# Experts' rows stored as 16-bit halves, turned by the DMA and put together by GpSimd; routing groups of 7, 7 and 10 tiles

**Profile.** The page is one execution under the profiler, slowest core; times in us unless marked ns, Lnnn a source line. Parts: engine busy times, 40 slices in busy tenths (PEclk is TensorE's granted clock), DMA queues, the critical chain, the costliest instruction groups (busy, mean ns, idle before and its releaser), DMA issues.

```text
span 1032.8 us, 15250 instructions
## 1 busy us (share of the span) xinstructions
PE 997.1 (97%) x6386; PEld 888.0 (86%) x6386; DVE 442.1 (43%) x876; ACT 340.4 (33%) x624; POOL 259.9 (25%) x158
## 2 busy tenths in 40 slices
PE   4999978999999999999999999999999999999998
PEld 3887767989999999999999998888888888888887
DVE  6899966513222232222322226534434344344332
ACT  6776622312222222221222224433333333333322
POOL 1004751600770614316070632301102011010000
PEclk9999998999999999999999999999999999999999
DMA  8998634431442331414142232201101011010000
GB/s 327 404 415 306 232 109 159 178 135 54 135 153 103 111 111 50 152 45 149 50 145 78 84 121 82 62 1 62 31 31 47 16 49 44 0 62 0 31 1 31
DMA packets 33483, 112.52 MB, mean 109 GB/s; under 512 B 4352, under 2 KB 17792, under 8 KB 28672
## 3 DMA queue, kind: packets, MB, share of 16 engines
q0 software_dynamic: 10032, 60.56, 16.6%
q1 hardware_dynamic: 23376, 50.91, 14.0%
HBM read 76.86 MB, written 34.60 MB: 108 GB/s over the span
## 4 chain that ended last, share of the span: by engine, by line
PE 84%; DMA 1%; issue 0%; DVE 0%; ACT 0%; POOL 0%; SPq 0%; ACTq 0%
PE bank L1071 21%; PE bank L1098 19%; PE bank L1125 19%; PE bank L1137 19%; PE bank L1051 2%; PE bank L1094 1%; PE bank L1093 1%; PE bank L1112 1%; DMA xg<-expert_rows 0%; DMA expert_rows<-x_all,row_b 0%; PE bank L1009 0%; DVE dx_lo L1711 0%; POOL expert_rows L520 0%; DVE slots L1719 0%; PE bank L984 0%
## 5 line engine op out<-in xcount | busy, mean ns | idle before, releaser
L1516 DVE SCALAR_TENSOR_TENSOR g_lo<-bank,g_hi 128x384 fp32r<-128x384 f32 x128 | 71.4, 557 | 315.9 <-ACT g_hi L731 315.9
L1098 PE MATMUL bank<-slots,g_hi 128*128 128x384 f32 x768 | 196.3, 336 | 0.0
L1137 PE MATMUL bank<-g_hi,slots 128*128 128x512 f32 x576 | 192.7, 389 | 0.0
L731 ACT ACTIVATE g_hi<-bank 128x448 fp32r<-128x448 f32 (+1 forms) x128 | 66.4, 519 | 353.9 <-PE bank L1094 184.1
L1071 PE MATMUL bank<-dx_hi,slots 128*128 128x448 f32 (+1 forms) x768 | 172.0, 359 | 1.5 <-issue 1.2
L1125 PE MATMUL bank<-dx_hi,slots 128*128 128x512 f32 x576 | 148.5, 393 | 0.6 <-DVE dx_lo L1711 0.6
L1071 PEld LDWEIGHTS bank<-dx_hi,slots 128*128 128x128 f32 x768 | 136.6, 189 | 8.1 <-issue 1.3
L1098 PEld LDWEIGHTS bank<-slots,g_hi 128*128 128x128 f32 x768 | 139.4, 188 | 2.5 <-issue 0.3
L1098 PE MATMUL bank<-slots,g_lo 128*128 128x384 f32 x384 | 128.9, 336 | 0.0
L1137 PEld LDWEIGHTS bank<-g_hi,slots 128*128 128x128 f32 x576 | 108.1, 188 | 22.5
L1125 PEld LDWEIGHTS bank<-dx_hi,slots 128*128 128x128 f32 x576 | 106.5, 188 | 22.1 <-issue 0.9
(11 more groups left out here) (142 smaller groups left out, 1112.7 us busy)
## 6 DMA issues: line engine op xcount, KB each, us to landing
raw_w<-w_all POOLq DMA_DIRECT2D x20, 1536.0 KB, 6.8
qk<-qk_t SPq DMA_DIRECT2D x11, 1024.0 KB, 9.5
expert_rows<-raw_w POOLq DMA_DIRECT2D x6, 1536.0 KB, 10.7
xg<-expert_rows SPq DMA_DIRECT2D x16, 576.0 KB, 4.2
expert_outs<-d_out SPq DMA_DIRECT2D x48, 192.0 KB, 1.9
vt<-v_pad SPq DMA_DIRECT2D x12, 512.0 KB, 10.2
ft<-f_t SPq DMA_DIRECT2D x11, 512.0 KB, 7.3
out<-d_out SPq DMA_DIRECT2D x18, 256.0 KB, 2.1
```

The costliest lines, as they stand in the source:

```text
L731: nc.scalar.activation(g_hi[:, s % 2, 0:n], pDH[s % 2][:, 0:n], ACT.Relu).then_inc(m_hhi, 1)
L1098: done = mm(pD[j][:, 0:D], g_part[:, s % 2, first:first + P], w_part, start=c == 0 and q == 0, stop=c == FK - 1 and q == 2)
L1137: done = mm(pD[j][:, :], slots[:, at:at + P], g_part[:, s % 2, :], start=c == 0 and n == 0, stop=c == FC - 1 and n == 2)
L1516: done = vec.scalar_tensor_tensor(g_lo[:, s % 2, 0:whole], pDH[s % 2][:, 0:whole], 0.0, g_hi[:, s % 2, 0:whole].bitcast(F32), ALU.max, ALU ...
```

**Old kernel.**

- time, median of 3: 1036.25 us (1035.16 to 1036.97)
- profiled execution, its own time: 1034.57 us
- span of its profile: 1032.8 us
- TensorE (PE) busy: 997.1 us, 97%
- VectorE (DVE) busy: 442.1 us, 43%
- ScalarE (ACT) busy: 340.4 us, 33%
- GpSimd (POOL) busy: 259.9 us, 25%
- DMA, mean over the span: 109 GB/s
- mean granted TensorE clock: 0.99 of full

**Reference program.**

```python
def _attn_ref(q, k, v, f_logit):                  # B, H, S, D = 4, 8, 768, 48
    f = 1.0 / (1.0 + np.exp(-f_logit))
    for t in range(S):
        state = f[:, :, t, :, None] * state + np.einsum('bhd,bhe->bhde', k[:, :, t], v[:, :, t])
        y[:, :, t] = np.einsum('bhd,bhde->bhe', q[:, :, t], state)
    return y

def _moe_ref(x, w_gate, w_noise, noise, w1, w2):  # x 3072 x 384, w1 8 x 384 x 1024, w2 8 x 1024 x 384
    noisy_logits = x @ w_gate + np.log1p(np.exp(x @ w_noise)) * noise
    top2 = np.argpartition(-noisy_logits, 2, axis=1)[:, :2]
...
    for e in range(E):
        for k in range(2):
            mask = top2[:, k] == e
            h = np.maximum(x[mask] @ w1[e], 0.0)
            out[mask] += top2_w[mask, k, None] * (h @ w2[e])
    return out

def _moe2_ref(x, w_in, w_out):                    # w_in 384 x 2048, w_out 2048 x 384
    h = x @ w_in
    g = h - np.tanh(h)
    return (g @ w_out).astype(np.float32)
```

**Change tried.** The rows in DRAM keep their bytes but not their order: a row of 384 float32 values is stored as 384 high 16-bit halves, then 384 low ones. ScalarE's copy of a tile from PSUM is made in two instructions for that, one for each half. The load of a part is one transposing DMA of 16-bit elements, so that the columns arrive with a channel per partition, and GpSimd puts the halves together in six copies a part (put_together). ScalarE and VectorE split from SBUF, three slices of 128 channels a part, in steps 3 to 5 of the part before. The transposes of TensorE and their PSUM traffic are gone. The rows' columns lie in x_cols, in room that th and g32 or the output tiles hold at other times. The routing groups become 7, 7 and 10 tiles, and the first two parts need the first two groups (14 tiles). The rare branches, which this input doesn't take, are changed to match.

```diff
 UT = 2
 NU = NT // UT
 F_RING, QK_RING, V_RING = 3, 4, 3
-GROUPS = (6, 6, 4, 8)
+GROUPS = (7, 7, 10)
 GROUP_AT = [sum(GROUPS[:i]) for i in range(len(GROUPS) + 1)]
 LAST = len(GROUPS) - 1
-FIRST_AT = {7: (0,), 13: (1,), 17: (2,)}
-SECOND_AT = {8: (0,), 14: (1,), 18: (2,)}
-RANKS_AT = {10: (0,), 16: (1,), 19: (2,)}
-PLACES_AT = {10: (0,), 16: (1,), 20: (2,)}
-ROWS_AT = {11: (0,), 16: (1,), 20: (2,)}
+FIRST_AT = {7: (0,), 14: (1,)}
+SECOND_AT = {8: (0,), 15: (1,)}
+RANKS_AT = {10: (0,), 16: (1,)}
+PLACES_AT = {10: (0,), 17: (1,)}
+ROWS_AT = {11: (0,), 18: (1,)}
 FLAG_AT = 22
 FIRST_W_HIGH = {16: (0,), 18: (1,), 19: (2,), 20: (3,)}
-FIRST_W_LOW = {21: (0,), 22: (1,), 23: (2,)}
+FIRST_W_LOW = {20: (0,), 21: (1,), 22: (2,), 23: (3,)}
 SECOND_W = {2: (0,), 3: (1,), 4: (2,), 5: (3, 4), 6: (5,), 7: (6, 7)}
-ROWS_WITHIN = 2
-EARLY = 2
-PACE = {(0, 0): 12, (0, 2): 13, (0, 4): 14, (1, 0): 17, (1, 2): 18, (1, 4): 19, (2, 0): 21, (2, 2): 22}
+EARLY = 1
+PACE = {(0, 0): 12, (0, 2): 13, (0, 4): 14, (0, 6): 15}
 GROUP = max(GROUPS)
 assert GROUP_AT[-1] == NT
 E, F = 8, 1024
...
 PARTS = [(e, *room) for room in ROOMS for e in range(2)] + [(e, *room) for e in range(2, E) for room in ROOMS]
 EARLY_PARTS = 2
 EARLY_STEPS = EARLY_PARTS * FK
-SECOND_ROWS_AT = 2
+TURN_AT = 3
 LAST_PART = len(PARTS) - 1
 M_STEPS = len(PARTS) * FK
 
...
 
 
 def build(nc, qkv, f, f_t, qk_t, v_pad, noise, w_route, w_all, consts, out):
-    expert_rows = nc.dram_tensor("expert_rows", (ROWS, D), F32, kind="Internal").ap()
+    expert_rows = nc.dram_tensor("expert_rows", (ROWS, 2 * D), U16, kind="Internal").ap()
     expert_outs = nc.dram_tensor("expert_outs", (ROWS, D), F32, kind="Internal").ap()
 
     ctx = ExitStack()
...
         g_hi = sb("g_hi", [P, 2, TB], F32R)
         g_lo = sb("g_lo", [P, 2, TB], F32R)
         half_sum = sb("half_sum", [P, D])
+        th, g32 = [turning[:, i * 2 * TB:(i + 1) * 2 * TB].rearrange("p (i c) -> p i c", i=2) for i in range(2)]
+
+        def turned(i):
+
+            n = PARTS[i][2]
+            words = xg[:, i % 2, :, :].rearrange("p j d -> p (j d)").bitcast(U16)
+            return words[:, 0:2 * DK * n].rearrange("p (g c) -> p g c", c=n)
+
+        def x_cols(i):
+
+            n = PARTS[i][2]
+            room = d_out[:, :, :].rearrange("p j d -> p (j d)") if i < EARLY_PARTS else turning[:, :]
+            return room[:, 0:DK * n].rearrange("p (k c) -> p k c", k=DK)
+
+        def x_words(i):
+            room = x_cols(i).rearrange("p k c -> p (k c)").bitcast(U16)
+            return room.rearrange("p (k c w) -> p k c w", k=DK, w=2)
         ya = sb("ya", [P, 2, D])
         yb = sb("yb", [P, 2, D])
         ymix = sb("ymix", [P, 2, D])
...
 
             def load_rows(i):
                 e, off, n = PARTS[i]
-                whole, row = n // P * P, e * CAP + off
-                sp.dma_start(xg[:, i % 2, 0:whole // P, :],
-                             expert_rows[row:row + whole, :].rearrange("(j p) d -> p j d", p=P)
-                             ).then_inc(xg_in[i % 2], 16)
-                if n > whole:
-                    sp.dma_start(xg[0:n - whole, i % 2, whole // P, :], expert_rows[row + whole:row + n, :]
-                                 ).then_inc(xg_in[i % 2], 16)
+                row = e * CAP + off
+                sp.dma_start(turned(i), expert_rows[row:row + n, :], transpose=True).then_inc(xg_in[i % 2], 16)
 
             sp.wait_ge(scattered, 2 * GROUP_AT[EARLY + 1] * 16)
             sp.wait_ge(q_scaled, NU)
...
                 row = n * P * ZERO_ROWS
                 rows = min(ZERO_ROWS, (CLEARED - row) // P)
                 pool.dma_start(expert_rows[row:row + rows * P, :].rearrange("(p j) d -> p (j d)", p=P),
-                               raw_w[:, 1, 0:rows * D]).then_inc(zeroed, 16)
+                               raw_w[:, 1, 0:rows * D].bitcast(U16)).then_inc(zeroed, 16)
 
             def scatter(q, n):
                 pool.wait_ge(rows_ready, 2 * n + 2)
...
                         of = GROUP_AT[q] + t
                         nc.gpsimd.indirect_dma_start(
                             out=expert_rows, out_offset=bass.IndirectOffsetOnAxis(ap=rows[:, of:of + 1], axis=0),
-                            in_=x_all[:, of, :], in_offset=None).then_inc(
+                            in_=x_all[:, of, :, :].rearrange("p h d -> p (h d)"), in_offset=None).then_inc(
                                 scattered_again if n > LAST else scattered if q <= EARLY else scattered_late, 16)
 
             pool.wait_ge(zeros_ready, 1)
...
             load(0, 1)
             for q in range(LAST):
                 scatter(q, q)
-            for i in range(EARLY_PARTS):
-                pool.wait_ge(xg_in[i], 32)
+            def put_together(i):
+
+                pool.wait_ge(xg_in[i % 2], 16 * (i // 2 + 1))
+                if i not in (0, EARLY_PARTS):
+                    pool.wait_ge(m_xlo, DK * i)
+                for k in range(DK):
+                    for half in range(2):
+                        done = nc.gpsimd.tensor_copy(x_words(i)[:, k, :, half], turned(i)[:, (1 - half) * DK + k, :])
+                    done.then_inc(m_x, 1)
+
+            put_together(0)
             for j in range(2):
                 pool.wait_ge(first_split, 2 * j + 2)
                 load(1, j)
+            put_together(1)
             scatter(LAST, LAST)
             for j in range(2):
                 pool.wait_ge(second_split, 4 * j + 4)
...
                     pool.wait_ge(w_split, (e - 2) * 2 + (j + 1))
                     load(e + 1, j)
 
-            for e in range(2, E + 1):
-                pool.wait_ge(m_y_ps, M_FIRST[parts_to(e - 2)])
-                for j in range(2):
-                    split(e, e % 2, j)
+            for i in range(EARLY_PARTS, EARLY_PARTS + 2):
+                put_together(i)
+            for i in range(EARLY_PARTS, len(PARTS)):
+                if i + 2 < len(PARTS):
+                    put_together(i + 2)
+                e = PARTS[i][0] + 2
+                if e <= E and i + 1 == parts_to(e - 2):
+                    pool.wait_ge(m_y_ps, M_FIRST[i + 1])
+                    for j in range(2):
+                        split(e, e % 2, j)
 
             def gather(t, rows_of):
                 if t >= 2:
...
 
             def keep_x(i):
                 act.wait_ge(x_ps, i + 1)
-                nc.scalar.activation(x_all[:, i, :].rearrange("p (h d) -> p h d", h=H),
-                                     pX[:, :].rearrange("p (h d) -> p h d", h=H)[:, :, 0:HD], ACT.Copy
-                                     ).then_inc(x_ready, 1)
+                words = pX[:, :].bitcast(U16).rearrange("p (h d w) -> p h d w", h=H, w=2)
+                for half in range(2):
+                    done = nc.scalar.activation(x_all[:, i, half, :].rearrange("p (h d) -> p h d", h=H),
+                                                words[:, :, 0:HD, 1 - half], ACT.Copy)
+                done.then_inc(x_ready, 1)
 
             def gate_rows(i):
                 act.wait_ge(gT_ps, i + 1)
...
                 for n in FIRST_W_HIGH.get(i, ()):
                     first_w_high(n)
                 if i == NT - 1:
-                    for j in range(ROWS_WITHIN):
-                        m_x_high(0, j)
+                    for k in range(DK):
+                        m_x_high(0, k)
                 keep_yT(i)
 
             def first_w_high(n):
...
                 else:
                     act.wait_ge(m_down, s + 1 - i)
 
-            def m_x_high(i, j):
-                first, rows = part_tile(PARTS[i][2], j)
-                t = M_FIRST[i] + j
-                act.wait_ge(m_xT_ps, t + 1)
-                nc.scalar.activation(dx_hi[:, i % 2, :, first:first + rows],
-                                     pDX[t % 2][:, 0:D].rearrange("p (k c) -> p k c", k=DK)[:, :, 0:rows], ACT.Copy
-                                     ).then_inc(m_xhi, 1)
+            def m_x_high(i, k):
+                n = PARTS[i][2]
+                act.wait_ge(m_x, DK * i + k + 1)
+                if i >= 2:
+                    act.wait_ge(m_up, (i - 1) * FK)
+                nc.scalar.activation(dx_hi[:, i % 2, k, 0:n], x_cols(i)[:, k, :], ACT.Copy).then_inc(m_xhi, 1)
 
             def m_h_high(s):
                 n = PARTS[s // FK][2]
...
             for i in range(NT):
                 attention(i)
             keep_x(NT - 1)
-            for j in range(ROWS_WITHIN, M_TILES[0]):
-                m_x_high(0, j)
             route_log(LAST, LAST)
             for s in range(EARLY_STEPS):
                 i, c = divmod(s, FK)
...
                     act.wait_ge(out_stored, b * DK * 16)
                 nc.scalar.activation(columns[:, j, :], pD[j][:, :], ACT.Copy).then_inc(d_y_act, 1)
 
-            for j in range(M_TILES[EARLY_PARTS]):
-                m_x_high(EARLY_PARTS, j)
+            for k in range(DK):
+                m_x_high(EARLY_PARTS, k)
             for s in range(EARLY_STEPS, M_STEPS):
                 i, c = divmod(s, FK)
```

(117 more changed lines are left out.)

**Estimate beforehand.** From the experts on, TensorE was taken to bound the kernel. The terms summed as 1036.25 - 18.5 - 7.9 - 1.5 + 2 = 1010.4 us; predicted 1010 us, range 1002 to 1026.

**After the run.** New time over old: 0.9922, so faster.

The changed kernel takes 1026.77 us (1026.0 to 1028.17, 4 runs), and the kernel before, timed beside it, 1035.7 us (1034.77 to 1036.97). The ratio is 0.9922, with a 95% interval of 0.9897 to 0.9947: faster by 8 to 9 us, where 26 us were forecast. Timed again later it was 0.9919 (0.9902 to 0.9935). The gain is clear of noise, though under 1%.

What follows compares the result with a forecast made beforehand.

Steps and rivals of the forecast that it cites:

- The removed transposes, 18.5 us: From the experts on, TensorE's 168 transposes for turning rows go, at 0.11 us each on the chain: 18.5 us gained.
- 14.9 us forecast for its 45 tiles: Third part to dense block: 45 turned tiles of 0.33 us no longer turned on TensorE, 14.9 us less.
- The wait at the end of attention, 7.9 us: TensorE's wait for the first expert's rows goes: four scatters leave the path, the load starts some 8 us earlier; 7.9 us gained.
- The third part, 2 us charged: Last scatters release the load about 202 us; 6 us load, 5 us copies; ready 214, wanted near 216; 2 us charged, clock included.
- 1.8 us shorter: First part to third part: all the prediction's terms for this stretch together, a change of -1.8 us.
- The old stall at the third part, 1.5 us credited: At the third part, 1.3 us idle and 0.50 + 0.57 us of serial ACT and DVE fall away; 1.5 us counted.
- What comes in hides in a part's 28 us: Steady stretch: turned load, six GpSimd copies a part and a second ACT copy a tile (about 0.5 us) have 28 us to hide.
- The way to the slower side: Turning load takes 31 us or more a part, 14 parts each wait 3 us or more: about 1050 us; slower overall 0.10.

**Why the prediction was right in its direction and wrong in its size.**

**The main cause of the outcome.** The kernel is faster because TensorE no longer turns the experts' rows: from the third part to the dense block it takes 387.87 us for 399.72. It is only 8 to 9 us faster, and not 26, and the largest piece of what is missing lies at the second part: 10.4 us by the profiles, for 6.2 us at the end of attention and 3.0 us behind the third part's start. ScalarE and VectorE copy out the first part's results only after all scatters. With the larger last routing group (10 tiles for 8) those now end 4.1 us later (206.28 for 202.15 us), and TensorE, which came 4.4 us earlier, stood 8.5 us and ran its next matmuls at a granted clock of 0.59. With only that wait taken out of the changed kernel it took 1017.45 us, ratio 0.985 for 0.992. The groups by themselves are a smaller part of it, since they bring the first part forward: the turning with the old groups gave 0.990 to 0.991, and the new groups without the turning made the kernel slower, 1.0048. At 1026.77 us the time lies just above the range of 1002 to 1026.

**The removed transposes, 18.5 us.** Right, and a little low. The price of 0.11 us a transpose was read off the chain and not off the mean duration, 274 ns, which overlaps. With GpSimd's long subtraction cut in pieces the longest stretch fell by 16.5 us (399.72 to 383.21), against 14.9 us forecast for its 45 tiles. In two parts of that stretch a tile cost 0.37 us and not the 0.33 of the forecast, which makes 16.7 us for 45: the forecast left out that some chunks beside a turn were slower too. In the changed kernel itself it fell by 11.85 us; the rest is told below, with what hides in a part.

**The wait at the end of attention, 7.9 us.** Wrong, on two counts. The forecast had the early scatters end 8 us sooner; they ended 4.7 us sooner (147.06 for 151.74 us). At the forecast's own 1.36 us a scatter, the four that left the path are 5.4 us. And it credited the whole old wait without laying the new steps on the path that it shortened: here, unlike in the steady stretch, nothing hides them. The load took 5.93 us for 4.03 and the copies 4.41 us, so the rows were whole at 157.47 us, where the plain load had landed at 156.21. TensorE's wait there grew from 7.9 to 11.4 us. The forecast had both prices (6 and 5 us, estimates) and used them only at the third part. What was gained up to the first up chunk, 2.95 us in one profile and about 0.7 us in a second, is about the 2.3 us that the turning of the first part's tiles had taken there, within what two executions differ by.

**The third part, 2 us charged.** This is the step that failed most. The forecast asked when the last scatters release the third part's load, and took that for their only user. The same semaphore is waited for by ScalarE and VectorE one part earlier, before the copies of the first part's results. In the kernel before this wait ended 0.54 us after ScalarE came to it, so there was no slack for four more scatters. The end of the scatters was estimated at about 202 us and was 206.28 us: they started 2.6 us earlier and not 9, since the routing of the last tiles on VectorE starts at the end of attention and that had hardly moved. With all its terms the forecast had this stretch 1.8 us shorter; it became 8.65 us longer, though seven tiles fewer were turned in it. The load, too, was mis-sized, 12.5 us (206.28 to 218.8) for the estimated 6, but that cost nothing here, since the columns were ready at 222 us, 9 us before ScalarE came to split them.

**The old stall at the third part, 1.5 us credited.** Wrong. TensorE stood 1.33 and 0.59 us there, where it had stood 1.30 and 0.30 us. The forecast let the stall go with the turns. It stayed without them, and the two splits still follow each other in series.

**What comes in hides in a part's 28 us.** True of the load (5.2 us, median) and of the copies (3.3 us for a part of 384 rows). Not foreseen was VectorE. Its dx_lo used to read one of its two operands from PSUM and now reads both from SBUF, and it stood until GpSimd's running instruction ended, up to 6.7 us. In one place TensorE waited 2.9 us for it, with 1.8 us of slower matmuls behind; with GpSimd's subtraction in four pieces both were gone. An instruction of VectorE that reads one operand from PSUM took its usual 0.55 us beside the same subtraction. The Trainium skill, in "SBUF — State Buffer", section "SBUF: two separate sides", says that VectorE with two SBUF inputs and a GpSimd instruction that reads SBUF shut each other out for a whole instruction. The traces agree: 6.74 us beside a subtraction of 7.04 us, and at most 2.03 us beside pieces of 1.84 us.

**The way to the slower side,** a turning load at 31 us a part, didn't come: it took 4.5 to 12.5 us from issue to landing, the longest with two weight loads of 1536 KB each in flight before it.

**What to carry to other kernels.**

Before a batch of work is made larger, list every instruction that waits for its semaphore, and read each one's idle time in the trace before: one that already waits a little, however harmless, has no slack. When a transform moves from the bound engine to others, price it in series at the first use, where nothing hides it, and apart from that in the steady loop. When an operand moves from PSUM to SBUF, look at what GpSimd runs at that time, and keep GpSimd's instructions short.

**What the runs showed of the hardware.**

A transposing load of 448 rows of 768 two-byte elements (672 KB) landed in 5.9 us at the end of attention; the plain load of the same rows in the kernel before took 4.0 us. GpSimd copied 448 two-byte elements a partition into every second place in 0.69 us (median), and six such copies of 384 took 3.30 us. With both operands in SBUF, VectorE's subtraction of 128 x 448 values took up to 6.74 us beside a GpSimd subtraction of 7.04 us, and 0.62 us at best; with one operand in PSUM one of 128 x 384 took 0.55 us beside a GpSimd subtraction of 6.83 us. After TensorE had stood for 8.5 us its granted clock was 0.59 of full over the next 6 us, and 1.00 after them; after the wait of 2.9 us at 283 us the matmuls were slower too, nine of an up chunk in 2.94 us and not 1.85, at a granted clock of 0.75 from 284 to 290 us.
